# Loading queries and keys without regrouping, and fills beside the turned probabilities in a fused attention and mixture-of-experts kernel

## The diff under test

Each head's q and k are loaded straight into the side-by-side tiles in tile order, in two loads per tensor and pair; the regrouping copies and the raw tiles are gone, and the copies out of PSUM become contiguous. In the first stretch, q and k of pair 1 are loaded ahead of the near rows, the embedding load moves to ScalarE's queue, the means of pairs 0 and 1 are read from SBUF, and the block loads 1 and 2 are issued behind them and behind q and k of pair 2. Some memsets are dropped, with a third near load made wider in their place. Fill 1 of pair 1 gets a bank of its own, fill 2 stands behind the first turned probabilities. Within later pairs, fill 0 stands before the scores of the first half, fill 2 before those of the second, and ScalarE copies the queries before its exponentials. The scores wait for the block maxima only ahead of their last matmuls.

```diff
-        q_heads = q.rearrange("b h (p j) d -> p (b h) (j d)", p=P)
-        k_heads = k.rearrange("b h (p j) d -> p (b h) (j d)", p=P)
+        q_heads = q.rearrange("b h (j p) d -> p (b h) j d", p=P)
+        k_heads = k.rearrange("b h (j p) d -> p (b h) j d", p=P)
...
             def load_qk(pair):
-                for dst, src, loaded, copied in ((k_raw, k_heads, k_loaded, k_regrouped),
-                                                 (q_raw, q_heads, q_loaded, q_regrouped)):
-                    if not (isinstance(pair, int) and pair == 0):
-                        sp.wait_ge(copied, pair)
-                    sp.dma_start(dst[:, :, :, :].rearrange("p h j d -> p h (j d)"),
-                                 src[:, bass.ds(2 * pair, 2), :]).then_inc(loaded, 16)
+                par = pair % 2
+                for dst, src, loaded, turned in ((k_side, k_heads, k_loaded, 2), (q_side, q_heads, q_loaded, 3)):
+                    if pair >= 2:
+                        sp.wait_ge(qk_filled, 3 * (pair - 2) + turned)
+                    for hh in range(2):
+                        sp.dma_start(dst[par][:, :, hh, :], src[:, 2 * pair + hh, :, :]).then_inc(loaded[par], 16)
...
-                    sp.dma_start(dst[PAD + QS:NEAR, 0:SUBS - 1, hh, 0:D], src[0:PAD, 0, 1:SUBS, :])\
+                    sp.dma_start(dst[PAD + QS:SUM0, 0:SUBS - 1, hh, 0:D], src[0:SUM0 - PAD - QS, 0, 1:SUBS, :])\
...
-                    mean = mean_heads[:, bass.ds(4 * it + 2 * par + hh, 1), :]
-                    sp.dma_start(v_win[slot][SUM0:COLS, :, hh, 0:D], mean.broadcast_to([NSUM, SUBS, D]))\
+                    row = NSUM * (2 * par + hh)
+                    sp.dma_start(v_win[slot][SUM0:COLS, :, hh, 0:D],
+                                 v_mean[row:row + NSUM, 0:1, :].broadcast_to([NSUM, SUBS, D]))\
                       .then_inc(v_loaded[slot], 16)
 
-            sp.dma_start(emb_sb[:, :], emb).then_inc(emb_loaded, 16)
             load_qk(0)
             sp.dma_start(v_blk[:, 0, :], v_blocks[:, 0, :]).then_inc(vb_loaded[0], 16)
-            sp.dma_start(tau_sb[:, 0:1], tau.broadcast_to([P, 1])).then_inc(tau_loaded, 16)
+            load_qk(1)
             sp.wait_ge(zeros_made, 1)
             load_near(0, 0, free=True)
-            load_qk(1)
+            sp.dma_start(tau_sb[:, 0:1], tau.broadcast_to([P, 1])).then_inc(tau_loaded, 16)
             sp.wait_ge(zeros_made, 2)
             load_near(0, 1, free=True)
             sp.wait_ge(mean_made, 1)
-            sp.dma_start(mean_dram[0:P, :], v_mean[:, 0, :]).then_inc(means_stored[0], 16)
-            sp.dma_start(v_blk[:, 1, :], v_blocks[:, 1, :]).then_inc(vb_loaded[1], 16)
-            sp.wait_ge(means_stored[0], 16)
             load_means(0, 0)
             load_means(0, 1)
             load_qk(2)
+            sp.dma_start(v_blk[:, 1, :], v_blocks[:, 1, :]).then_inc(vb_loaded[1], 16)
+            sp.dma_start(mean_dram[0:P, :], v_mean[:, 0, :]).then_inc(means_stored[0], 16)
             sp.dma_start(v_blk[:, 2, :], v_blocks[:, 2, :]).then_inc(vb_loaded[2], 16)
             load_qk(3)
+            sp.wait_ge(means_stored[0], 16)
             sp.wait_ge(late_zeros_made, 1)
             sp.wait_ge(means_stored[1], 16)
...
             def fill(it, par, f, bank=7, first=False):
 
                 pair = 2 * it + par
-                if f == 0:
-                    pe.wait_ge(k_regrouped, pair + 1)
+                if pair == 1 and f == 1:
+                    pe.wait_ge(q_loaded[par], 32)
+                    pe.wait_ge(emb_moved, 1)
+                elif pair == 1 and f == 2:
+                    pe.wait_ge(qk_moved_act, 2 * pair + 1)
+                elif f == 0:
+                    pe.wait_ge(k_loaded[par], 32 * (pair // 2 + 1))
...
-                pe.wait_ge(kmax_made, pair + 1)
+                pe.wait_ge(qk_moved_dve, pair + 1)
                 pe.wait_ge(qk_moved_act, 2 * pair + 2)
...
+                pe.wait_ge(kmax_made, pair + 1)
+                for t in range(GT):
                     for s in range(2):
                         i = 2 * (GT * g + t) + s
...
-            def pair_step(it, par, fills):
+            def pair_step(it, par, between=None):
 
                 pair = 2 * it + par
                 nxt = (it, 1) if par == 0 else (it + 1, 0)
                 turn_probs(it, par, 0)
-                scores(*nxt, 0)
-                if fills:
+                if between:
+                    between()
+                    scores(*nxt, 0)
                     fill(it + 1, par, 0)
+                else:
+                    fill(it + 1, par, 0)
+                    scores(*nxt, 0)
                 values(it, par, 0)
                 if pair > 0:
                     turn_pair(pair - 1)
-                if fills:
-                    fill(it + 1, par, 1)
+                fill(it + 1, par, 1)
                 if pair > 0:
                     wait_turned(pair)
                 turn_probs(it, par, 1)
+                fill(it + 1, par, 2)
                 scores(*nxt, 1)
-                if fills:
-                    fill(it + 1, par, 2)
                 values(it, par, 1)
...
-            for f in range(3):
-                fill(0, 1, f)
-            pair_step(0, 0, True)
-            pair_step(0, 1, True)
+            fill(0, 1, 0)
+            fill(0, 1, 1, bank=6)
+            pair_step(0, 0, between=lambda: fill(0, 1, 2))
+            pair_step(0, 1)
...
                 if fills:
-                    regroup_q(it + 1, par)
                     move_k(it + 1, par)
                 if pair > 0:
                     move_pair(pair - 1)
                 move_prob(it, par, 1)
-                exps(*nxt, 0)
                 if fills:
                     move_q(it + 1, par)
+                exps(*nxt, 0)
...
-                dve.memset(v_win[i][QS:SUM0, 1:SUBS - 1, :, 0:D], 0.0)
...
             row_max(0, 0, 0)
             sum_blocks()
             row_max(0, 0, 1)
-            regroup_k(0, 1, first=True)
-            move_kq(0, 1, first=True)
+            add_halves()
+            move_kq(0, 1, first=True, bank=6)
             key_max(0, 1)
```

More of the change, by code:

```diff
@@ L165, in build @@
         hots.close()
-        q_raw = sb("q_raw", [P, 2, TILES, D], scope=one)
-        k_raw = sb("k_raw", [P, 2, TILES, D], scope=one)
+        sb("filler2", [P, 4 * TILES * D], scope=one)
         q_side = [sb(f"q_side{i}", [P, TILES, 2, D], scope=one) for i in range(2)]
@@ L249, in build @@
         before_made = sem("before_made")
[L250 to L253, removed]
+        k_loaded = [sem(f"k_loaded{i}") for i in range(2)]
+        q_loaded = [sem(f"q_loaded{i}") for i in range(2)]
         v_loaded = [sem(f"v_loaded{i}") for i in range(4)]
@@ L546, in _ @@
                 after(pool.memset(v_win[i][:, SUBS - 1, :, :], 0.0))
-                after(pool.memset(v_win[i][QS:SUM0, :, :, :], 0.0))
                 after(pool.memset(v_win[i][0:SUM0, :, :, D:D + 1], 1.0))
@@ L709, in fill @@
                 elif f == 1:
-                    pe.wait_ge(q_regrouped, pair + 1)
+                    pe.wait_ge(q_loaded[par], 32 * (pair // 2 + 1))
                     if not first:
@@ L766, in values @@
                 if isinstance(n, int) and n == 0:
-                    pe.wait_ge(emb_moved, 1)
+                    pe.wait_ge(qk_moved_dve, 2)
                 if g == 0:
@@ L830, in _ @@
             scores(0, 0, 1, first=True)
-            for f in range(3):
-                fill(0, 1, f)
-            pair_step(0, 0, True)
-            pair_step(0, 1, True)
-            pair_step(1, 0, True)
-            pair_step(1, 1, True)
+            fill(0, 1, 0)
+            fill(0, 1, 1, bank=6)
+            pair_step(0, 0, between=lambda: fill(0, 1, 2))
+            pair_step(0, 1)
+            pair_step(1, 0)
+            pair_step(1, 1)
             def logits(bank):
@@ L874, in slots @@
                 mm.then_inc(slots_made, 1)
-            pair_step(2, 0, True)
+            pair_step(2, 0)
             logits(4)
@@ L1115, in move_k @@
                     act.wait_ge(kmax_made, pair - 1)
-                act.copy(k_t[par][:, PAD:PAD + S].rearrange("p (c j) -> p j c", j=TILES)[:, 0:4, :],
-                         psum[:, bank, :].rearrange("p (j c) -> p j c", c=P)).then_inc(qk_moved_act, 1)
+                act.copy(k_t[par][:, PAD:PAD + 4 * P], psum[:, bank, :]).then_inc(qk_moved_act, 1)
             def move_q(it, par, bank=7):
@@ L1122, in move_q @@
                 act.wait_ge(qk_filled, 3 * pair + 3)
-                act.activation(q_t[par][:, :].rearrange("p (c j) -> p j c", j=TILES)[:, 2:6, :],
-                               psum[:, bank, :].rearrange("p (j c) -> p j c", c=P), ACT.Copy, scale=SCALE)\
+                act.activation(q_t[par][:, 2 * P:6 * P], psum[:, bank, :], ACT.Copy, scale=SCALE)\
                    .then_inc(qk_moved_act, 1)
[L1127 to L1134, removed]
             def exps(it, par, g, first=False):
@@ L1156, in move_pair, with pair_step @@
```

(19 more changed lines are left out.)

## The computation

```python
# q, k, v: (2, 8, 768, 64)
k_sum = k.reshape(B, H, 24, 32, D).max(axis=3)          # block maxima of the keys
v_sum = v.reshape(B, H, 24, 32, D).mean(axis=3)         # block means of the values
scores_l = scale * q @ k.T, kept where |i - j| < 16     # else -1e9
scores_s = scale * einsum(q, k_sum) + log(32)
a = softmax(concatenate([scores_l, scores_s]))
x = a @ concatenate([v, v_sum])                         # (2, 8, 768, 64) -> rows (1536, 512)
# then top-1 of 8 experts by cosine, weight w, and a dense layer
x = w * (relu(x @ w1[e]) @ w2[e])                       # 512 -> 1024 -> 512
h = relu(x @ w_in)                                      # 512 -> 2048
out = (h * h) @ w_out                                   # 2048 -> 512
```

## The kernel as it stood

| | |
|---|---|
| Time | 543.22 us (543.08 to 545.64) |
| Span of the profiled execution | 541.1 us |
| Mean granted TensorE clock | 0.987 |
| Busy: PE, DVE, ACT, POOL | 95%, 50%, 43%, 17% |
| PE busy in 10:20, 20:30, 30:40, 40:50 us | 5.52, 8.08, 9.79, 8.05 us |
| Granted clock there | 0.87, 0.79, 1.00, 0.83 |
| DMA share there | 1.01, 0.98, 0.47, 0.65 |
| PE busy in 160:541 us | 377.71 of 381.00 us |

### Its profile

How to read it: one execution, slowest core, us unless ns; L and a number is a source line. 1 busy time by engine, 2 the same in 40 slices (tenths; PEclk the granted TensorE clock), 3 DMA queues, 4 the chain that set the end, 5 groups by cost and what they waited for, 6 DMA issues and landing times.

```text
span 541.1 us, 9598 instructions
## 1 busy us (share of the span) xinstructions
PE 515.8 (95%) x3866; PEld 442.7 (82%) x3866; DVE 270.2 (50%) x442; ACT 234.6 (43%) x413; POOL 89.9 (17%) x123
## 2 busy tenths in 40 slices
PE   7598978799999999999999999999999999999997
PEld 6487867688998989899888888888888888888885
DVE  6577877667766867547762323243222334222222
ACT  5586856655675664535652222133222233222221
POOL 6671221212553021351010000000000000000000
PEclk9798999899999999999999999999999999999999
DMA  8955677895869848687410000040000012000002
GB/s 244 272 165 129 189 191 233 237 358 170 296 207 348 294 168 306 191 315 250 161 57 0 1 0 1 15 141 0 2 1 0 1 39 79 0 1 0 1 0 78
DMA packets 62657, 69.53 MB, mean 129 GB/s; under 512 B 22512, under 2 KB 47088, under 8 KB 62232
## 3 DMA queue, kind: packets, MB, share of 16 engines
q1 hardware_dynamic: 59160, 57.36, 33.5%
q0 software_dynamic: 3456, 11.60, 6.2%
HBM read 58.88 MB, written 10.06 MB: 127 GB/s over the span
## 4 chain that ended last, share of the span: by engine, by line
PE 84%; DVE 5%; DMA 5%; SPq 2%; ACT 1%; issue 1%; POOL 1%; ACTq 0%; DVEq 0%; POOLq 0%
PE psum L932 26%; PE psum L934 25%; PE psum L933 25%; DMA k_raw<-in_k 1%; PE psum L926 1%; DMA x_rows_sb<-x_rows,gather_tab 1%; PE psum L718 1%; DMA v_blk<-in_v 1%; PE psum L1036 1%; POOL v_blk L581 1%; DVE neg_max L1397 1%; DMA mean_rows<-v_mean 1%; PE psum L845 1%; PE psum L780 1%; SPq L378 1%
## 5 line engine op out<-in xcount | busy, mean ns | idle before, releaser
L1781 DVE TENSOR_TENSOR h_sq<-h_relu 128x512 f32<-128x512 f32 x48 | 33.2, 692 | 140.2 <-ACT h_relu L1331 140.2
L1331 ACT ACTIVATE h_relu<-psum 128x512 f32<-128x512 f32 x48 | 28.7, 598 | 145.8 <-PE psum L934 145.8
L932 PE MATMUL psum<-wb_hi,h_hi 128*128 128x512 f32 x208 | 82.5, 396 | 0.1
L934 PE MATMUL psum<-wb_hi,h_lo 128*128 128x512 f32 x208 | 81.1, 390 | 0.0
L933 PE MATMUL psum<-wb_lo,h_hi 128*128 128x512 f32 x208 | 81.0, 389 | 0.0
L932 PE MATMUL psum<-x_hi,win_hi 128*128 128x512 f32 x192 | 74.9, 390 | 0.0
L933 PE MATMUL psum<-x_lo,win_hi 128*128 128x512 f32 x192 | 74.7, 389 | 0.0
L934 PE MATMUL psum<-x_hi,win_lo 128*128 128x512 f32 x192 | 74.7, 389 | 0.0
L932 PE MATMUL psum<-x_hi,wa_hi 128*128 128x256 f32 x224 | 63.8, 285 | 0.0
L934 PE MATMUL psum<-x_hi,wa_lo 128*128 128x256 f32 x224 | 63.4, 283 | 0.0
L933 PE MATMUL psum<-x_lo,wa_hi 128*128 128x256 f32 x224 | 63.4, 283 | 0.0
(11 more groups left out here) (211 smaller groups left out, 873.4 us busy)
## 6 DMA issues: line engine op xcount, KB each, us to landing
w_raw<-in_moe_w SPq DMA_DIRECT2D x56, 512.0 KB, 5.6
win_raw<-in_moe_w_in POOLq DMA_DIRECT2D x8, 512.0 KB, 6.5
w_raw<-in_moe_w_out SPq DMA_DIRECT2D x8, 512.0 KB, 4.4
k_raw<-in_k SPq DMA_DIRECT2D x8, 384.0 KB, 3.6
q_raw<-in_q SPq DMA_DIRECT2D x8, 384.0 KB, 4.9
v_blk<-in_v SPq DMA_DIRECT2D x3, 1024.0 KB, 6.1
v_win<-in_v SPq DMA_DIRECT2D x16, 192.0 KB, 3.5
x_rows<-x_all SPq DMA_DIRECT2D x8, 384.0 KB, 4.8
```

The lines of the kernel that those rows point to most:

```text
L932: pe.matmul(o, l_hi, r_hi, start=start, stop=False)
L934: return pe.matmul(o, l_lo, r_hi, start=False, stop=stop)
L1331: act.activation(h_relu[f % 2][:, :], ps_h2[:, f % 2, :], ACT.Relu).then_inc(relu_made, 1)
L1781: dve.tensor_tensor(h_sq[f % 2][:, :], h_relu[f % 2][:, :], h_relu[f % 2][:, :], ALU.mult)\
```

## Forecast, written ahead of the run

Up to 91 us chains between TensorE, ScalarE, VectorE and the q and k loads bind, from 99 us TensorE; 543.2 + 4.2 + 0.3 = 547.7, less a little for a higher clock: 547.2 us, range 540.5 to 550.5 us.

## Timing with the edit

Slower: a run takes 4.3% more time than it did.

The changed kernel took 567.73 us (565.43 to 571.33), the kernel before 543.36 us (543.08 to 545.64), each the median of four runs: a ratio of 1.043 (95% interval 1.039 to 1.047), 24.4 us slower. I had forecast 547.2 us.

A forecast was written before the change was run, and what follows sets the result against it.

The forecast's parts named there:

- Perhaps 5 with the fuller queues: SyncE's queue ahead of block 1's load: four means loads and four pair 2 loads delay its issue 4.1, perhaps 5 us.
- The late load of block 1: Block 1's load, issued later, delays pair 4's first fill from 41.98 to about 46.5 us; 4 to 4.5 us come on top.
- pair 4's keys: Before the change, their load stands behind block 1's stored means, and pair 2's step stands still until they land.
- The gain of the first stretch: Pair 1's early keys, second bank and later last fill take 4 to 5 us off, then lost waiting for pair 4's keys.
- a higher clock after the start: After the start, a higher clock takes a little off the sum, from 547.7 to 547.2 us.
- The order within a pair: Queries copied before exponentials, TensorE waiting for VectorE's copies: 0.3 to 0.7 us longer per steady pair; 0.3 in the sum.
- The strongest other way: Block 1's load lands as early as before, queues having drained; 4 to 5 us gain stays: 539 us; chance of faster 0.22.

## Review

### Why the prediction was wrong

The direction was right and the size was not: 24.4 us where I had forecast 4, outside my range.

**The step that failed is one that the sum did not have.** The sum took the near loads at their old price. "Perhaps 5 with the fuller queues" was all I allowed for the time in SyncE's queue ahead of block 1's load, with nothing for the third of the loads that bring neighbouring rows of v, widened from 15 to 17 rows so that memsets could go. That load is the main cause. Behind each one SyncE's next issue stood for mostly 2.3 to 2.5 us, with the DMA share at 0.08 and 18 GB/s, one piece of 256 bytes every 14 ns: one DMA engine of sixteen at work. With 15 rows and the memsets back the changed kernel took 549.04 instead of 567.73 us; with 16 rows 549.34; and the kernel before with only the 17 rows took 558.49 us, 2.5% slower. The counts of packets say the same: besides its pieces each load of 17 rows brought 14 packets of 4 bytes fewer than one of 15 rows, as for 1 engine instead of 15. The diff has this line. I read it as 2 rows more to load and two memsets fewer.

**The late load of block 1 was real, and larger than I said.** I had it issued 4.1 to 5 us later and pair 4's first fill at 46.5 us. In the changed kernel it was issued 16.2 us later (31.78 against 15.55 us) and the fill began at 58.15 us. With 15 rows the load was issued 9.5 us later (25.05 us) and the fill began at 48.95 us. So the term was too small by about half even without the wide load: I missed that SyncE itself falls behind. The two issues of pair 1's queries kept its queue 5.8 us (6.0 with 15 rows), and the four loads of means, which I had at 1.68 us, took 3.43 us with 15 rows, now that they read from SBUF. Moving block 1's load forward, in the kernel with 15 rows and the old order within a pair, took 3.3 us off (from 546.28 to 542.98 us), against the 4 to 4.5 us of my sum. Nor did TensorE stand still for pair 4's keys before the change, as I wrote: it waited 0.66 us at that fill, and issuing block 1's load earlier in the kernel before won nothing (545.12 us, ratio 1.002).

**The gain of the first stretch was lost, as forecast, but earlier than I said.** Pair 1's last fill came 4.2 us sooner. It was not pair 4's keys that took this first but pair 2's, waited for 13.09 us in the changed kernel and 6.2 with 15 rows. Other orders of the loads moved the wait and won nothing clear over the kernel before: the kernel before with all of pair 1's re-ordering and its own loads took 544.11 us (ratio 0.998, 0.996 to 1.001); in the changed kernel with 15 rows and the keys of pair 2 put ahead (543.41 us, 0.998), the values of pair 0 waited 7.28 us; with only block 1's load put ahead, the kernel before did not move. That the first 30 us are bound by what the DMA engines can move is likely for the kernel before, whose DMA share was 1.01 and 0.98 in 10 to 20 and 20 to 30 us. It is not so in the changed kernel, where it was 0.44 and 0.36 and SyncE's queue stood; with 15 rows it was 0.69 and 0.80, and which of the two binds there is not shown.

**The clock went the other way.** I had taken a little off for a higher clock after the start. TensorE stood still in most of 20 to 30 us (0.32 us busy), and its granted clock in 10 to 20, 20 to 30 and 30 to 40 us was 0.63, 0.50 and 0.51 instead of 0.87, 0.79 and 1.00. What this costs was not separated from the waits.

**The small pieces were not in the sum either.** In the kernel before, loading q and k in pieces of 256 bytes instead of 1536, the regrouping kept, cost 2.7 us: 173 GB/s instead of 255 between 10 and 20 us at the same DMA share. This is a net figure, with twice the issues of q and k against it and shorter copies out of PSUM for it.

**The order within a pair was under-priced and for the wrong reason.** This is the order with fills ahead of the scores and the queries copied ahead of the exponentials. I had 0.3 us for it; with 15 rows, putting the old order back took 2.8 us off. In a steady pair, for which I had 0.3 to 0.7 us, the new order costs next to nothing in the changed kernel (8.19 us a pair against 8.13 with the old order). The likely reason is that ScalarE's copy of the queries fell from 1.12 to 0.60 us when it became contiguous, which I did not foresee. With the copies left strided and the regroupings in place, the same order cost the kernel before 6.1 us by the ratio (9.47 us a pair against 8.14). In the changed kernel it costs where keys are late, because scores that were ready stand behind the waiting fill: 1.3 of the 2.8 us at pair 4.

The parts, taken out one after the other: 18.7 us for 17 rows, 2.8 for the order within a pair, 3.3 for the place of block 1's load. Together 24.8, which is 567.73 less 542.98 us and no check by itself; the check is that what is left (542.98 us, ratio 0.997, 0.995 to 1.000) is the kernel before within half a per cent. The strongest other way that I had named, the block load landing as early as before with the gain kept, at 539 us, was not reached: with that load early, 15 rows and the old order the time was 542.98 us, and pair 2's keys were waited for 8.23 us.

Not settled: whether the removed memsets are worth anything by themselves. They came back together with the narrower load, and the 17 rows in two loads without them (559.31 us) paid for 16 more issues at 0.83 us.

### What to carry to other kernels

Look at the first dimension of every DMA that a change touches, also when it changes by one or two rows: going from 15 rows to 17 cost 18.7 us here, going to 16 cost nothing. Where one queue issues nearly all loads, its own time is a resource like an engine's, and an early consumer gained nothing here while the next consumer's loads came late. And work that waits for a load should stand behind the work that does not.

### What the runs showed of the hardware

- A load of 17 partitions by 11 pieces of 256 bytes ran at 18 GB/s with a DMA share of 0.08, 71 pieces in 1 us, one after the other. The next issue of the same queue, however small (512 bytes of tau), stood 2.47 us until it was about through.
- By the counts of packets, the same load with 15 and 16 rows went over 15 and 16 engines, with 17 rows over 1, and a single row of 11 pieces over 11: 14 packets of 4 bytes fewer for each load of 17 rows than for one of 15.
- ScalarE's copy of 128x512 float32 from PSUM took 1.05 to 1.15 us where it wrote every sixth element, and 0.59 to 0.63 us where it wrote them in a row.
- The issue of a load of 16 partitions kept SyncE's queue for 0.40 us and that of a load of one partition for 0.81 us, where one of 15 kept it 0.42 us.
